# Tokens on the partitions: another layout for the last group's second-layer products, and an earlier read-out of the group ahead

## The chip, the cores and the metric

One core of one Trainium2 chip runs the whole program. The metric is device time of one execution in microseconds (us), the median of several executions.

## The reference

A dynamic convolution over time (7 taps, 8 heads of 24 channels, softmax weights) gives x of 8192 tokens by 192 channels. Two feed-forward layers follow, each 192 to 2048 to 192.

```python
w = exp(weight_gen - max); w = w / (sum(w) + 1e-9)
x = einsum('bshk,bskhg->bshg', w, x_unf)         # 8192 x 192
h = x @ moe_w_in;   x = (maximum(h, 0) ** 2) @ moe_w_out
h = x @ moe2_w_in;  out = (h * sigmoid(1.702 * h)) @ moe2_w_out
```

## The kernel before

**Groups and pairs.** The tokens go through in 16 groups of 512 (four blocks of 128 tokens). For each group and each layer the 2048 hidden channels are taken in 8 *pairs* of two 128-channel chunks. [...] Then PE multiplies `g_hi` and `g_lo` by the output weights into `acc` (PSUM). Every product is thus made of parts: hi times hi, lo times hi, hi times lo, all of type float32r.

**One step of PE** is `both_products(s, b)` (L923): the hidden products of pair `s`, and the output products of pair `b`, two pairs older. All are 64-row products with 512 moving columns. Two of them, one on the lower 64 rows of the array and one on the upper 64, stand side by side. I call such a side-by-side couple a *slot*. `both_products` has 9 slots of hidden products and 10 of output products. The output weights are the stationary operand, the 512 tokens are moving, so `acc[...][:, 0, :]` (*main*, channels 0 to 127) and `acc[...][:, 1, :]` (*rest*, channels 128 to 191 from the hi weights on the first 64 partitions, from their lo part on the other 64) hold channels on the partitions.

**Read-out of a group**, step "out": ScalarE copies the upper half of rest (L585), VectorE transposes main (L722), adds the halves of rest (L724), transposes them (L727), and SyncE's queue stores 24 pieces. Only then may another group write to the same `acc`.

**The order** of all this is written out by hand in `opening`, `a_round` (a loop over groups) and `closing`. `closing` holds the last group (15) in the second layer: its pairs (15,0) to (15,7), and the read-out of group 14 placed among them. Group 14's sums lie in `acc[GELU]`, those of group 15 in `acc[RELU2]`.

**The end.** When no hidden products are left, the last two pairs' output products go by `output_product` (L879): 10 products each of all 128 rows and 512 columns. Then group 15's sums, with channels on the partitions, are copied to SBUF (L730 by VectorE, L588 by ScalarE), turned by PE (`fold_eye`, L1083, plain float32 with 64 moving columns; `ident`, L1087, transposes), copied again (L591, L732) and stored by two DMAs (L634 on ScalarE's queue, L450 on SyncE's).

## Time and profile before

| | |
|---|---|
| median of 3 runs | 1127.06 us (1126.71 to 1128.18) |
| profiled execution, its own time | 1127.48 us |
| its span in the trace | 1125.5 us, so 2.0 us lie around the span |
| PE busy | 1120.2 us, 100% of the span |
| VectorE, ScalarE busy | 719.7 us (64%), 663.8 us (59%) |
| granted TensorE clock | 0.999 of full |

PE is TensorE's matmuls and PEld its weight loads, DVE is VectorE, ACT is ScalarE, SPq and ACTq are DMA issues on the queues of SyncE and ScalarE. A matmul's recorded duration has its streaming time and the way through the array in it, so durations of neighbours overlap: what one costs is the distance between starts.

### The profile page before, as it was taken

What the parts mean: (1) busy time and instruction counts of PE and PEld (TensorE: products, weight loads), DVE (VectorE), ACT (ScalarE), POOL (GpSimd) and SP (SyncE); (2) the same over time, 40 slices, a digit from 0 to 9 for tenths busy, and PEclk for the clock granted to TensorE, in tenths of its full rate; (3) what the DMA queues carried; (4) which work ended last, traced back from release to release, by engine and by line L of the source; (5) the groups of instructions that cost most, each with busy time, mean ns of one, the idle gap of its engine ahead of it and who ended that gap; (6) DMA issues with size and microseconds to landing.
All of it is one profiled execution on the core that took longest, in us unless ns stands there. A gap on an engine that the chain in (4) does not pass through costs nothing.

```text
span 1125.5 us, 25370 instructions
## 1 busy us (share of the span) xinstructions
PE 1120.2 (100%) x9857; PEld 959.7 (85%) x9857; DVE 719.7 (64%) x874; ACT 663.8 (59%) x709; POOL 3.2 (0%) x10
## 2 busy tenths in 40 slices
PE   9999999999999999999999999999999999999998
PEld 8888888888888888888888888888888888888887
DVE  8885684846758467584766847558485685845332
ACT  6874755656565555656555656465655656555543
POOL 1000000000000000000000000000000000000000
PEclk9999999999999999999999999999999999999999
DMA  6410101010010100101001010010101001000001
GB/s 197 153 64 15 46 7 45 14 49 14 6 43 14 49 14 9 43 11 49 14 12 44 7 49 14 17 42 7 46 14 49 13 6 44 14 14 15 1 5 26
DMA packets 78943, 36.46 MB, mean 32 GB/s; under 512 B 58124, under 2 KB 75532, under 8 KB 78792
## 3 DMA queue, kind: packets, MB, share of 16 engines
q1 hardware_dynamic: 78314, 35.55, 11.9%
q10 hardware_dynamic: 606, 0.60, 0.2%
q8 instruction: 15, 0.25, 0.1%
q14 instruction: 8, 0.07, 0.0%
HBM read 24.30 MB, written 6.29 MB: 27 GB/s over the span
## 4 chain that ended last, share of the span: by engine, by line
PE 100%; DVE 0%; issue 0%
PE hidden L933 41%; PE acc L952 20%; PE acc L944 20%; PE acc L948 10%; PE hidden L937 5%; PE hidden L1008 1%; PE acc L1000 1%; PE hidden L834 0%; PE acc L1031 0%; PE acc L888 0%; PE acc L891 0%; PE acc L897 0%; PE acc L896 0%; PE acc L895 0%; PE hidden L1083 0%; DVE first L732 0%
## 5 line engine op out<-in xcount | busy, mean ns | idle before, releaser
L933 PE MATMUL hidden<-xin,win 64*128 64x512 f32 x4064 | 700.3, 386 | 0.0
L944 PE MATMUL acc<-g_hi,wout 64*128 64x512 f32 x2032 | 541.7, 386 | 0.0
L933 PEld LDWEIGHTS hidden<-xin,win 64*128 64x128 f32 x4064 | 483.1, 184 | 66.1
L689 DVE TENSOR_TENSOR g_lo<-gate,g_hi 128x1024 fp32r<-128x1024 f32 x256 | 313.4, 1224 | 231.4 <-ACT g_hi L540 226.6
L944 PEld LDWEIGHTS acc<-g_hi,wout 64*128 64x128 f32 x2032 | 374.0, 184 | 32.9
L952 PE MATMUL acc<-g_lo,wout 64*128 64x512 f32 x1016 | 311.5, 386 | 0.0
L948 PE MATMUL acc<-g_lo,wout 64*128 64x512 f32 x1016 | 311.4, 386 | 0.0
L952 PE MATMUL acc<-g_hi,wout 64*128 64x512 f32 x1016 | 311.3, 386 | 0.0
L523 ACT ACTIVATE first<-hidden 128x1024 f32<-128x1024 f32 x128 | 131.3, 1026 | 199.4 <-PE hidden L933 199.2
L536 ACT ACTIVATE gate<-hidden 128x1024 f32<-128x1024 f32 x128 | 131.1, 1024 | 194.5 <-PE hidden L933 193.4
L948 PEld LDWEIGHTS acc<-g_lo,wout 64*128 64x128 f32 x1016 | 186.9, 184 | 16.8 <-DVE g_lo L689 0.4
L952 PEld LDWEIGHTS acc<-g_hi,wout 64*128 64x128 f32 x1016 | 187.0, 184 | 16.5
L952 PEld LDWEIGHTS acc<-g_lo,wout 64*128 64x128 f32 x1016 | 186.9, 184 | 16.5
L687 DVE CAST g_hi<-gate 128x1024 fp32r<-128x1024 f32 x122 | 84.4, 692 | 125.7 <-ACT gate L533 125.7
L540 ACT ACTIVATE g_hi<-gate 128x1024 fp32r<-128x1024 f32 x128 | 135.7, 1060 | 4.3 <-ACT gate L536 0.2
L533 ACT ACTIVATE gate<-first 128x1024 f32<-128x1024 f32 x127 | 134.6, 1060 | 5.9
L937 PE MATMUL hidden<-xin,tail 64*128 64x512 f32 x508 | 100.8, 386 | 0.0
L325 DVE TENSOR_TENSOR term<-window,probs 128x768 f32<-128x768 f32 x92 | 87.6, 953 | 3.9
L359 DVE TENSOR_TENSOR attn<-attn,term 128x768 f32<-128x768 f32 x88 | 83.6, 950 | 0.0
L937 PEld LDWEIGHTS hidden<-xin,tail 64*128 64x128 f32 x508 | 49.5, 184 | 8.2
L564 ACT ACTIVATE xin<-raw 128x512 fp32r<-128x512 f32 x14 | 8.9, 632 | 35.1 <-DMA raw<-term 35.1
L714 DVE TENSOR_TENSOR xin<-raw,xin 128x512 fp32r<-128x512 f32 x14 | 9.7, 692 | 26.8 <-ACT xin L564 26.8
(105 smaller groups left out, 355.5 us busy)
## 6 DMA issues: line engine op xcount, KB each, us to landing
window<-x SPq DMA_DIRECT2D x14, 960.0 KB, 4.7
out<-work SPq DMA_DIRECT2D x360, 16.0 KB, 1.4
raw<-term SPq DMA_DIRECT2D x336, 16.0 KB, 1.8
work<-moe_w_out SPq DMA_DIRECT2D x8, 384.0 KB, 3.8
probs<-weight_gen SPq DMA_DIRECT2D x1, 1568.0 KB, 10.0
work<-moe_w_in SPq DMA_DIRECT2D x3, 512.0 KB, 4.7
work<-moe_w_in SPq DMA_DIRECT2D x5, 256.0 KB, 4.2
work<-moe_w_in SPq DMA_DIRECT2D x7, 128.0 KB, 4.2
```

Source lines behind the costliest of these rows:

```text
L325: return eng.tensor_tensor(dst.rearrange("p t (h g) -> p t h g", h=H), xs, w.to_broadcast([P, t1 - t0, H, G]), ALU.mult)
L523: nc.scalar.activation(first[:, s.k, :], hidden_of(s), ACT.Relu).then_inc(hidden_taken, 1)
L533: nc.scalar.activation(gate[:, s.k, :], first[:, s.k, :], ACT.Square).then_inc(squared, 1)
L536: nc.scalar.activation(gate[:, s.k, :], hidden_of(s), ACT.Gelu_apprx_sigmoid).then_inc(hidden_taken, 1)
L540: nc.scalar.activation(g_hi[:, s.k, :], gate[:, s.k, :], ACT.Copy).then_inc(hi_done[GELU], 1)
L687: nc.vector.tensor_copy(g_hi[:, s.k, :], gate[:, s.k, :]).then_inc(hi_done[RELU2], 1)
L689: nc.vector.tensor_tensor(g_lo[:, s.k, :], gate[:, s.k, :], g_hi[:, s.k, :], ALU.subtract).then_inc(g_ready, 1)
L933: return nc.tensor.matmul(hidden[:, s.k, chunk, :], w[rows, wi, odd if place else even], xt[rows, xi, :], start=start, stop=stop)
L937: return nc.tensor.matmul(hidden[:, s.k, chunk, :], last_lo[rows, s.j, :], xt[rows, xi, :], start=False, stop=False)
L944: return nc.tensor.matmul(acc[b.acc][:, 0, :], wo[rows, 2 * b.j + c, wcols], g_hi[rows, b.k, c * N:(c + 1) * N], start=start, stop=False)
L948: return nc.tensor.matmul(acc[b.acc][:, 0, :], wo[rows, 2 * b.j + c, 0:P], g_lo[rows, b.k, c * N:(c + 1) * N], start=False, stop=stop)
L952: return nc.tensor.matmul(acc[b.acc][:, 1, :], wo[rows, 2 * b.j + c, P:2 * P], g[rows, b.k, c * N:(c + 1) * N], start=start, stop=stop)
```

## The change

In group 15's second layer the operands of the output products change places. The stationary operand is now 64 (at the end 128) hidden channels by 128 tokens of `g_hi` or `g_lo`, and the output weights are moving. `g_hi` meets 384 columns (192 channels of hi weights and 192 of their lo part, in two halves of a bank), `g_lo` meets 192. Block `t` of 128 tokens has its own bank, `last_sums(t)`, so all four banks of both `acc` are in use, and the sums have tokens on the partitions. For this:

- ScalarE copies the second layer's output weights into the first layer's place (`w_last`) with the columns put in order, in four parts of three copies, behind pairs (14,3) to (14,6).
- PE runs `last_products` in place of `both_products` for b = (15,0) to (15,5), and `output_last` for (15,6) and (15,7). For the last pair, blocks 2 and 3 go into banks of `hidden` (`apart`, all of 192 columns).
- Since group 15 now needs `acc[GELU]` too, the read-out of group 14 stands ahead of pair (15,1) on ScalarE and VectorE, where it stood behind it. PE waits for it ahead of block 1 of b = (15,0).
- The x of group 15's second layer is written with its columns in the order of tokens (`taken`, `placed`, in the step "split").
- Copies to SBUF, `fold_eye`, transposes and second copies at the end go. In their place ScalarE copies each block's lo half and VectorE adds the hi half to it (twice for blocks 2 and 3), and three DMAs store: blocks 0 and 1 (ScalarE's queue), 2 (the same), 3 (SyncE's).

```diff
@@ closing
-    steps += [pair(i + 1, n + 12 + p, p % 2, p, GELU, x=RELU2, acc=RELU2) for p in range(2)]
+    steps += [pair(i + 1, n + 12, 0, 0, GELU, x=RELU2, acc=RELU2)]
     steps += [other("out", i, after=n + 11)]
-    steps += [pair(i + 1, n + 14 + p, p % 2, p + 2, GELU, x=RELU2, acc=RELU2) for p in range(6)]
+    steps += [pair(i + 1, n + 13 + p, (p + 1) % 2, p + 1, GELU, x=RELU2, acc=RELU2) for p in range(7)]
@@ SyncE
-            sp.wait_ge(upper_out, 1)
-            sp.dma_start(last_dram[:, 2:4, :], last_tokens[:, 2:4, :]).then_inc(out_done, 16)
+            sp.wait_ge(token_out, 6)
+            sp.dma_start(last_dram[:, 3, :], last_tokens[:, 3, :]).then_inc(out_done, 16)
@@ places
+        def last_sums(t):
+            return acc[GELU if t % 2 else RELU2][:, t // 2, 0:2 * D]
+        def final_sums(t):
+            return hidden[:, 0, t - 2, 0:D]
@@ ScalarE
                 elif s.what == "last":
+                    for m, t in enumerate((2, 3, 0, 1)):
+                        if m == 0:
+                            act.wait_ge(g_used, s.after)
+                        if m >= 2:
+                            act.wait_ge(tokens_summed, t + 1)
+                        nc.scalar.activation(last_low[:, t, :], last_sums(t)[:, D:2 * D],
+                                             ACT.Copy).then_inc(low_copied, 1)
...
+            def last_weights(part):
+                rows = slice(4 * part, 4 * part + 4)
+                src, dst = wout[GELU][:, rows, :], w_last[:, rows, :]
+                act.wait_ge(g_used, FIRST_N + 16 * ROUNDS + 4)
+                nc.scalar.activation(dst[:, :, 0:D], src[:, :, 0:D], ACT.Copy).then_inc(w_last_in, 1)
+                nc.scalar.activation(dst[:, :, D:D + P], src[:, :, 2 * P:2 * D], ACT.Copy).then_inc(w_last_in, 1)
+                nc.scalar.activation(dst[:, :, D + P:2 * D], src[:, :, D:2 * P], ACT.Copy).then_inc(w_last_in, 1)
             for s in closing(ROUNDS):
                 do(s)
-            act.wait_ge(lower_out, 1)
+                if s.what == "pair" and s.layer == GELU and s.g == GROUPS - 2 and 3 <= s.j < 7:
+                    last_weights(s.j - 3)
+            act.wait_ge(token_out, 4)
             act.dma_start(last_dram[:, 0:2, :], last_tokens[:, 0:2, :]).then_inc(out_done, 16)
+            act.wait_ge(token_out, 5)
+            act.dma_start(last_dram[:, 2, :], last_tokens[:, 2, :]).then_inc(out_done, 16)
@@ VectorE
                 elif s.what == "last":
+                    for m, t in enumerate((2, 3, 0, 1)):
+                        dve.wait_ge(low_copied, m + 1)
+                        to = last_tokens if t < 2 else last_most
+                        nc.vector.tensor_tensor(to[:, t, :], last_sums(t)[:, 0:D], last_low[:, t, :],
+                                                ALU.add).then_inc(token_out, 1)
+                    for t in range(2, TG):
+                        dve.wait_ge(tokens_summed, t + 1)
+                        dve.wait_ge(token_out, t - 1)
+                        nc.vector.tensor_tensor(last_tokens[:, t, :], final_sums(t), last_most[:, t, :],
+                                                ALU.add).then_inc(token_out, 1)
@@ PE, the last two pairs
+            def by_tokens(b, t, g, stop=False):
+                for c in range(2):
+                    src = g[:, b.k, c * N + P * t:c * N + P * t + P]
+                    n = 2 * D if g is g_hi else D
+                    last = nc.tensor.matmul(last_sums(t)[:, 0:n], src, w_last[:, 2 * b.j + c, 0:n], start=False,
+                                            stop=stop and c == 1)
+                return last
+            def apart(b, t, g):
+                for c in range(2):
+                    src = g[:, b.k, c * N + P * t:c * N + P * t + P]
+                    last = nc.tensor.matmul(final_sums(t), src, w_last[:, 2 * b.j + c, 0:D],
+                                            start=g is g_hi and c == 0, stop=g is g_lo and c == 1)
+                    if g is g_hi:
+                        nc.tensor.matmul(final_sums(t), src, w_last[:, 2 * b.j + c, D:2 * D], start=False, stop=False)
+                return last
+            def output_last(s):
+                end = s.j == PAIRS - 1
                 pe.wait_ge(hi_done[s.layer], in_layer(s))
+                for t in range(TG):
+                    if end and t >= 2:
+                        apart(s, t, g_hi)
+                        apart(s, t, g_lo).then_inc(tokens_summed, 1)
+                    else:
+                        by_tokens(s, t, g_hi)
+                        if t == 0:
+                            pe.wait_ge(g_ready, s.n + 1)
+                        last = by_tokens(s, t, g_lo, stop=end or t >= 2)
+                        if end:
+                            last.then_inc(tokens_summed, 1)
+                if not end:
+                    last.then_inc(g_used, 1)
@@ PE, b = (15,0) to (15,5); hidden_half and hidden_tail as in both_products
+            def last_products(s, b):
+                def pair_of_streams(t_low, t_high, g, start=False):
+                    n = 2 * D if g is g_hi else D
+                    for c in range(2):
+                        for rows, t in ((low, t_low), (high, t_high)):
+                            last = nc.tensor.matmul(last_sums(t)[:, 0:n], g[rows, b.k, c * N + P * t:c * N + P * t + P],
+                                                    w_last[rows, 2 * b.j + c, 0:n], start=start and c == 0, stop=False)
+                    return last
+                for m in range(4):
+                    hidden_half(low, 0, m, start=m == 0)
+                    hidden_half(high, 1, m, start=m == 0)
+                hidden_tail(low, 0, X_REST)
+                hidden_tail(high, 1, X_TWIN).then_inc(tile_done, 1)
+                output_free(b, False)
+                pe.wait_ge(w_last_in, 3 * (b.j // 2 + 1))
+                pe.wait_ge(g_used, b.n)
+                pe.wait_ge(hi_done[b.layer], in_layer(b))
+                for t in range(2):
+                    if begin and t == 1:
+                        pe.wait_ge(out_turned, GROUPS - 1)
+                        pe.wait_ge(out_summed, GROUPS)
+                    pair_of_streams(t, 2 + t, g_hi, start=begin)
+                    if t == 0:
+                        pe.wait_ge(g_ready, b.n + 1)
+                    last = pair_of_streams(t, 2 + t, g_lo)
+                last.then_inc(tile_done, 1)
+                pe.wait_ge(tile_done, 2 * b.n + 1)
+                for m in range(4):
+                    hidden_half(high, 0, m, stop=m == 3)
+                    last = hidden_half(low, 1, m, stop=m == 3)
+                last.then_inc(hidden_done, 1)
+                pe.wait_ge(tile_done, 2 * b.n + 2)
+                for t in range(2):
+                    pair_of_streams(2 + t, t, g_hi)
+                    last = pair_of_streams(2 + t, t, g_lo)
+                last.then_inc(g_used, 1)
```

On PE, one step of group 15 stood as follows before (b = (15,1); a row is an instruction or a run of alike ones, two instructions to a slot; `acc` has the sums, `hidden` the next pair's products):

```order
L933 MATMUL hidden<-xin,win 128x512 x7
L937 MATMUL hidden<-xin,tail 128x512 x2
L944 MATMUL acc<-g_hi,wout 128x512 [waits hi_done1,g_used,piece_lo]
L952 MATMUL acc<-g_hi,wout 128x512
L944 MATMUL acc<-g_hi,wout 128x512
L952 MATMUL acc<-g_hi,wout 128x512
L944 MATMUL acc<-g_hi,wout 128x512 [waits tile_done]
L933 MATMUL hidden<-xin,win 128x512
```

The same step, with the change, on PE in full:

```order
L1060 MATMUL hidden<-xin,win 128x512 [waits hidden_taken]
L1060 MATMUL hidden<-xin,win 128x512 x7
L1064 MATMUL hidden<-xin,tail 128x512 x2
L1071 MATMUL acc<-wout,g_hi 128x384 [waits g_used,hi_done1,w_last_in,piece_lo]
L1071 MATMUL acc<-wout,g_hi 128x384 x3
L1071 MATMUL acc<-wout,g_lo 128x192 [waits g_ready]
L1071 MATMUL acc<-wout,g_lo 128x192 x3
L1071 MATMUL acc<-wout,g_hi 128x384 x4
L1071 MATMUL acc<-wout,g_lo 128x192 x4
L1060 MATMUL hidden<-xin,win 128x512 [waits tile_done]
L1060 MATMUL hidden<-xin,win 128x512 x7
L1071 MATMUL acc<-wout,g_hi 128x384 [waits tile_done]
```

Behind its last row come 3 more of 384 columns, 4 of 192, 4 of 384 and 4 of 192. So 20 output products of 512 columns have become 16 of 384 and 16 of 192, and the remaining 8 hidden products stand together instead of among them.

On ScalarE, the rows from the work of pair (15,0) to that of (15,1), before (L585 is the read-out of group 14):

```order
L536 ACTIVATE gate<-hidden 128x1024 [waits g_ready,hidden_done]
L540 ACTIVATE g_hi<-gate 128x1024 [waits g_used,hidden_taken]
L536 ACTIVATE gate<-hidden 128x1024 [waits g_ready,hidden_done]
L540 ACTIVATE g_hi<-gate 128x1024 [waits g_used,hidden_taken]
L585 ACTIVATE work<-acc 64x512 [waits out_summed,g_used]
```

The same with the change:

```order
L552 ACTIVATE gate<-hidden 128x1024 [waits g_ready,hidden_done]
L556 ACTIVATE g_hi<-gate 128x1024 [waits g_used,hidden_taken]
L601 ACTIVATE work<-acc 64x512 [waits out_summed,g_used]
L552 ACTIVATE gate<-hidden 128x1024 [waits g_ready,hidden_done]
L556 ACTIVATE g_hi<-gate 128x1024 [waits g_used,hidden_taken]
```

The copy L585 (now L601) moved ahead of pair (15,1), and its wait for `g_used` with it.

## Rows read from the trace of the kernel before

**Rows 1.** The page, busy time, share of the span and instructions of each engine.

```profile
PE 1120.2 (100%) x9857; PEld 959.7 (85%) x9857; DVE 719.7 (64%) x874; ACT 663.8 (59%) x709; POOL 3.2 (0%) x10
```

**Rows 2.** The chain that ended last, from 1119 us: start, us, what.

```profile
1119.99 0.84 PE hidden L1083 x8
...
1121.37 0.56 DVE first L732
```

**Rows 3.** Timeline of PE: start, us, instruction; two steps of group 15.

```profile
1088.98 0.39 PE L948 MATMUL acc<-g_lo,wout 64*128 64x512 f32 x1
1089.20 1.08 PE L933 MATMUL hidden<-xin,win 64*128 64x512 f32 x8
...
1093.51 1.08 PE L933 MATMUL hidden<-xin,win 64*128 64x512 f32 x8
```

**Rows 4.** Timeline from 1110 us, all engines: the last two pairs, the end.

```profile
1114.82 0.39 PE L948 MATMUL acc<-g_lo,wout 64*128 64x512 f32 x1
1115.14 0.73 PE L888 MATMUL acc<-g_hi,wout 128*128 128x512 f32 x2
...
1116.48 1.22 DVE L689 TENSOR_TENSOR g_lo<-gate,g_hi 128x1024 fp32r<-128x1024 f32 x1 [3.08 <-ACT g_hi L540]
...
1119.60 0.39 PE L897 MATMUL acc<-g_lo,wout 128*128 128x512 f32 x1
...
1121.67 0.39 ACTq L634 DMA_DIRECT2D out<-first  x1
1121.96 0.35 SPq L450 DMA_DIRECT2D out<-first  x1
```

**Rows 5.** Timeline from 20 us: PE restarts after a wait for g_lo.

```profile
20.93 0.18 PEld L948 LDWEIGHTS acc<-g_lo,wout 64*128 64x128 f32 x1 [0.39 <-DVE g_lo L689]
20.93 0.49 PE L948 MATMUL acc<-g_lo,wout 64*128 64x512 f32 x1
20.93 0.18 PEld L952 LDWEIGHTS acc<-g_lo,wout 64*128 64x128 f32 x1
...
21.03 0.19 PEld L948 LDWEIGHTS acc<-g_lo,wout 64*128 64x128 f32 x1
```

**Rows 6.** Timeline from 0 us: float32 transposes of 128 moving columns.

```profile
11.70 1.75 PEld L1000 LDWEIGHTS acc<-ident,first 128*128 128x128 f32 x16
```

**Rows 7.** Timeline of ACT, idle time ahead of an instruction in brackets.

```profile
1064.06 1.06 ACT L540 ACTIVATE g_hi<-gate 128x1024 fp32r<-128x1024 f32 x1
1066.96 1.03 ACT L536 ACTIVATE gate<-hidden 128x1024 f32<-128x1024 f32 x1 [1.83 <-PE hidden L933]
...
1088.49 1.03 ACT L536 ACTIVATE gate<-hidden 128x1024 f32<-128x1024 f32 x1 [2.19 <-PE hidden L933]
...
1090.63 0.59 ACT L585 ACTIVATE work<-acc 64x512 f32<-64x512 f32 x1
```

**Rows 8.** Timeline of DVE: the read-out of group 14.

```profile
1091.78 0.71 DVE L722 STREAM_TRANSPOSE work<-acc 128x512 f32<-128x512 f32 x1
...
1092.41 0.64 DVE L724 TENSOR_TENSOR work<-acc,work 64x512 f32<-64x512 f32 x1
```

**Rows 9.** Groups by shape: busy us, mean ns of one.

```profile
L298 ACT ACTIVATE wout<-work 128x768 fp32r<-128x768 f32 x8 | 6.6, 831 | 0.0
L298 ACT ACTIVATE win<-work 128x512 fp32r<-128x512 f32 x4 | 2.4, 628 | 6.0 <-DMA work<-moe_w_in 6.0
...
L548 ACT ACTIVATE xin<-acc 128x256 fp32r<-128x256 f32 x1 | 0.4, 383 | 1.0 <-PE acc L1000 1.0
...
L643 DVE TENSOR_TENSOR probs<-probs,stat 128x224 f32<-128x224 f32 x3 | 1.2, 391 | 0.1
```

**Rows 10.** DMA issues, 1085 to 1126 us: KB each, median us from issue to landing.

```profile
out<-work SPq DMA_DIRECT2D x24, 16.0 KB, 1.5
out<-first ACTq DMA_DIRECT2D x1, 192.0 KB, 2.3
out<-first SPq DMA_DIRECT2D x1, 192.0 KB, 3.1
```

More of the change, by code:

```diff
@@ L882, in output_product @@
+            def output_last(s):
                 end = s.j == PAIRS - 1
-                main, rest2 = acc[s.acc][:, 0, :], acc[s.acc][:, 1, :]
-                chunks = [(wout[s.layer][:, 2 * s.j + c, :], g_hi[:, s.k, c * N:(c + 1) * N],
-                           g_lo[:, s.k, c * N:(c + 1) * N]) for c in range(2)]
                 pe.wait_ge(hi_done[s.layer], in_layer(s))
-                for w, hi, lo in chunks:
-                    nc.tensor.matmul(rest2, w[:, P:2 * P], hi, start=False, stop=False)
@@ L889, in output_product @@
-                pe.wait_ge(g_ready, s.n + 1)
-                for c, (w, hi, lo) in enumerate(chunks):
-                    last = nc.tensor.matmul(rest2, w[:, P:2 * P], lo, start=False, stop=end and c == 1)
-                if end:
-                    last.then_inc(rest_summed, 1)
-                for c, (w, hi, lo) in enumerate(chunks):
-                    nc.tensor.matmul(main, w[:, 0:P], hi, start=False, stop=False)
-                    nc.tensor.matmul(main, w[:, 2 * P:], hi, start=False, stop=False)
-                    last = nc.tensor.matmul(main, w[:, 0:P], lo, start=False, stop=end and c == 1)
@@ L1074, in _ @@
                 run(a_round(i), behind_round(i))
-            for s in run(closing(ROUNDS), behind_round(ROUNDS)):
-                output_free(s, False)
-                output_product(s)
-            pe.wait_ge(consts, 3)
-            pe.wait_ge(rest_copied, 1)
-            for t in range(TG):
-                nc.tensor.matmul(hidden[:, t // 2, t % 2, P:D], last_rest[:, t * P:t * P + P], fold_eye[:],
-                                 start=True, stop=True)
-            pe.wait_ge(main_copied, 1)
-            for t in range(TG):
-                last = nc.tensor.matmul(hidden[:, t // 2, t % 2, 0:P], last_main[:, t * P:t * P + P], ident[:],
-                                        is_transpose=True, start=True, stop=True)
-                if t % 2:
-                    last.then_inc(tokens_summed, 1)
+            left = run(closing(ROUNDS), behind_round(ROUNDS))
+            for b in left:
+                output_last(b)
 _INS = ["x", "weight_gen", "moe_w_in", "moe_w_out", "moe2_w_in", "moe2_w_out"]
```

63 lines of the change are left out of this document (35 added, 28 removed).

## The prediction

> **What bounds the kernel now.** I began with the busy times of the page: PE works 100% of the span, VectorE and ScalarE about 60% [rows 1]. So two things can change the time: what PE has to do, and what lies behind its last product. Then I read the chain of work that ended last: near the end it is PE without a gap, then the turning products L1083, and one copy by VectorE [rows 2]. Then the timeline of PE in group 15, for the price of a slot. Two steps start 4.31 us apart (1089.20 and 1093.51), and a step has 19 slots: 0.227 us for a slot of 512 columns [rows 3]. At 2.4 GHz 512 columns stream in 0.213, so 0.0135 is overhead. In the last two pairs, whose products take all 128 rows, the second starts at 1115.14 + 0.73 - 0.39 = 1115.48 and the twentieth at 1119.60, 18 distances of 0.229 [rows 4]. Last, I read which waits end late on ScalarE and VectorE. ScalarE idles about 2 us of every step until hidden products are there [rows 7]: both engines follow PE, with time to spare.
>
> **Output products of group 15.** Removed: 6 x 10 slots of 0.227 and 20 of 0.229, together 18.20 us. Added: 60 slots of 384 columns (6 x 8, then 8, then 4) and 72 of 192 (6 x 8, 8, 4, and 12 from `apart`). A slot of 384 streams in 0.160, with overhead 0.1735 (0.176 at full rows): 48 x 0.1735 + 12 x 0.176 = 10.44. For a slot of 192 the trace has no row, and streaming would give 0.080 + 0.0135 = 0.0935. But each product brings a new stationary operand of 128 columns. Its load is hidden under a slot of 0.227, and may not be under a short one. Two places show how fast loads follow one another. After a wait PE starts loads at 20.93 for both halves of the rows at once, and the next load of the lower half at 21.03 [rows 5]: 0.10, and the two halves load side by side. The 8 passes of 64 columns of L1083, whose streaming would take 0.03 each, come 0.84 / 8 = 0.105 apart [rows 2]. I take 0.105: 72 x 0.105 = 7.56. Together 18.00, so PE gains 0.2 us. The bounds of this term: with 0.0935 it gains 1.0. From above the nearest rows give three prices. Float32 transposes of 128 columns come 1.75 / 16 = 0.109 apart, 0.85 ns a column [rows 6]; a slot of 192 at that rate costs 0.164, and the term is +4.0. Loads are recorded with 0.18 each [rows 5]; if none could start before the one ahead had ended, every slot of either kind would cost 0.18, 132 x 0.18 = 23.8, or +5.6. And by the column, L1083's passes cost 1.64 ns, 0.315 for 192: +14.9. I stay near the low end, since rows 5 show the very type of operand (float32r, 64 rows) loading at 0.10.
>
> The Trainium skill bears on this ("TensorE: Matmul & The Clock Gate", section "Back-to-back issue gap"): a sustained stream of load and product pairs runs at about 81 ns each at 128 columns. This trace's shortest distance is the 0.105 above, and the measurement decides; by the page a slot of 192 would be set by streaming, and the sum would be 0.8 us lower.
>
> **Read-out of group 14, moved by one pair.** Its start hangs on the last product of (14,7), whose record ends at 1088.98 + 0.39 = 1089.37 [rows 3]. VectorE now starts L722's work at about 1089.41, and L724's follows 0.63 later and takes 0.64 [rows 8]: sums read at 1090.68. ScalarE's copy (0.59 [rows 7]) is ready at 1090.0, in time. PE comes to block 1 at 1089.20 + 5 x 0.227 + 2 x 0.1735 + 2 x 0.105 = 1090.89, with its load at 1090.79. That is 0.1 us behind the read-out: cost nothing, and no more than 0.2 if it slips. Behind the waiting copy on ScalarE stands pair (15,1)'s work. It started at 1088.49, and will start at 1090.0 and have `g_hi` at 1092.1; VectorE's `g_lo` follows at 1093.4. PE asks for them at 1093.5 + 1.1 = 1094.6, so the cover is 1.2 us. The 24 stores on SyncE's queue start some 2 us earlier, with nothing behind them but the last store.
>
> **Weight copies on ScalarE.** Four times 0.83 + 0.63 + 0.38 = 1.84 us, by the copies of the same numbers of elements [rows 9]. The first set starts behind `g_hi` of (14,3), at 1064.06 + 1.06 = 1065.12, and ends at 1066.96, just when the next pair's work started; it fills its 1.83 of idle time, the others have 2.19 [rows 7]. Cost nothing: PE needs that pair's `g_hi` a step later. The reordered columns in "split" touch 5 instructions whose result is due some 16 us later; also nothing.
>
> **The end.** Before, the last product starts at 1119.60 and has streamed at 1119.81, and SyncE's queue issues the last store at 1121.96 [rows 4]: 2.15 us for turning and copies. After: the way through the array 0.39 - 0.21 = 0.18, the step to VectorE 0.02, one addition of 128x192, 0.37 from the 0.39 of 128x224 [rows 9], and 0.03 to the issue (L732 ends at 1121.93 [rows 2], the issue is at 1121.96). That is 0.60, a gain of 1.55. The four copies and other additions lie beside the last pair's products, if they keep up: the addition for block 2 is released one block (6 x 0.105 = 0.63) ahead of that for block 3, and takes 0.37. `g_lo` of pair (15,7) is made from 1116.48 to 1117.70 [rows 4]. The last hidden products stood in slot 15 of 19 (3.40 us into the step), and now have 9 x 0.227 + 4 x 0.1735 + 4 x 0.105 = 3.16 ahead of their end, so `g_lo` comes 0.2 to 0.4 earlier. PE asks for it at about 1117.6: 0.2 us of cover, and any lateness goes straight into the time.
>
> **The last store.** Before, 192 KB took 3.1 us from issue to landing, beside another 192 KB, which took 2.3; stores of 16 KB take 1.5 [rows 10]. Now the last has 96 KB, with 96 KB issued a little ahead of it. Between 1.5 and 3.1 I take 2.4, nearest to the 192 KB that went first: a gain of 0.7 (bounds 0 and 1.6).
>
> **Sum.** -0.2 (PE) - 1.55 (end) - 0.7 (store) = -2.45 us. Against the profiled execution's own 1127.48 (span 1125.5 and 2.0 around it) this is 1125.0. That execution is 0.4 above the median of the runs shown, so I forecast 1124.9, 0.2% below. What a measurement can tell from no change is about 0.2%, here 2.25 us, or 1124.8: the forecast stands on that line.
>
> **Rivals.**
> - *Short slots cost more.* The mechanism that turns the result: 72 slots of 192 columns are set by something slower than 0.105. The gain of 2.45 is used up once a slot costs 0.105 + 2.45 / 72 = 0.139. At 0.164 to 0.18 the time is 1124.9 + 4.2 to 5.8, about 1130. For it: recorded loads of 0.18, and 0.85 ns a column in rows 6, the rows nearest in length. Against it: rows 5. Chance 0.09. At 1.64 ns a column it is 1140; only for it: the shortest passes of the trace cost as much as ones twice as long. Chance 0.09.
> - *Issue.* A slot of the first six steps has two instructions. The trace never shows two in less than 0.227. Were this a bound, the 96 slots that replace 60 would all cost 0.227, 21.8 for 13.4 us: 1133. Against it: in rows 5 two loads start in the same 10 ns, and the queue can run ahead through hidden slots. Chance 0.07, with a third of it for a mild form. The Trainium skill's rule here (same page, section "What happens when you issue a matmul") is 62 ns for a MATMUL decoded by the sequencer's program; that would be 0.124 for a short slot of two, an estimate of +0.9 us.
> - *The end gives little.* PE's term is as I say, but ScalarE and VectorE trail behind the last pair, or the last store takes the full 3.1 us. Worth 0.7 to 1.5: about 1126. Chance 0.07.
>
> **How the numbers follow.** The forecast's case has 0.68, with its own range 1123.7 (PE gains 1.0) to 1125.9 (slot 0.11, store 2.9), split by the line at 1124.8 into 0.36 faster and 0.32 within 0.2%. To the latter come 0.07 and the mild 0.02: 0.41. Slower: 0.09 + 0.09 + 0.05 = 0.23. The range leaves out 1133, 1140 and a little below: 1123.5 to 1130.5.
>
> **What would show it.** Steps of group 15 starting about 4.27 us apart, short slots 0.105 apart; block 1 of (15,0) without idle time ahead of it; 0.6 us from PE's last streaming to SyncE's issue; landing in 2.4 us. The prediction is wrong if steps are 4.5 us or longer, or if PE waits for `g_lo` of (15,7).

## The result: 2.6 us faster, and the profile after

| | before | after |
|---|---|---|
| median | 1127.41 us (1126.71 to 1128.59, 13 runs) | 1124.81 us (1124.52 to 1126.20, 13 runs) |
| ratio | | 0.9975, 95% interval 0.9968 to 0.9983 |
| span of the profiled execution | 1125.5 us | 1123.0 us, granted clock 1.0 |

The page of the changed kernel, span and busy times:

```profile
span 1123.0 us, 25546 instructions
PE 1119.1 (100%) x9933; PEld 989.7 (88%) x9933; DVE 720.5 (64%) x878; ACT 671.0 (60%) x723; POOL 2.9 (0%) x9
```

PE is still busy for all of the span [rows 1]. So the 2.5 us of the span can only have come from what PE does and from what lies behind it. About 0.2 us more lie outside the span: the median execution takes about 2.0 us longer than its span before and 1.8 after. The prediction took 2.0 for both, and the runs don't show where the difference comes from. PE's timeline of the changed kernel, parts of its first two steps of group 15 and the start of the third:

```profile
1089.06 1.08 PE L1060 MATMUL hidden<-xin,win 64*128 64x512 f32 x8
1089.97 0.40 PE L1064 MATMUL hidden<-xin,tail 64*128 64x512 f32 x2
...
1093.43 1.14 PE L1060 MATMUL hidden<-xin,win 64*128 64x512 f32 x8
1094.39 0.41 PE L1064 MATMUL hidden<-xin,tail 64*128 64x512 f32 x2
1094.61 0.53 PE L1071 MATMUL acc<-wout,g_hi 64*128 64x384 f32 x4
1094.96 0.38 PE L1071 MATMUL acc<-wout,g_lo 64*128 64x192 f32 x4
1095.16 0.56 PE L1071 MATMUL acc<-wout,g_hi 64*128 64x384 f32 x4
1095.54 0.39 PE L1071 MATMUL acc<-wout,g_lo 64*128 64x192 f32 x4
1095.74 1.14 PE L1060 MATMUL hidden<-xin,win 64*128 64x512 f32 x8
...
1097.81 1.14 PE L1060 MATMUL hidden<-xin,win 64*128 64x512 f32 x8
```

Three things are to be read here. The steps start at 1089.06, 1093.43 and 1097.81: 4.37 to 4.38 us each, where it had been 4.31 [rows 3] and 4.27 was predicted. A block is two long and two short slots. The one behind hidden slots takes 0.55 us (1094.61 to 1095.16), the one behind another block 0.58 (1095.16 to 1095.74), where 2 x 0.1735 + 2 x 0.105 would be 0.557. In single records the second block goes 0.200, 0.174, 0.089, 0.110: it is the long slot behind two short ones that is dear. And the four hidden slots that open a step take 0.91 us in the first step (1089.06 to 1089.97), four times the 0.227 of before, but 0.96 in the next (1093.43 to 1094.39).

The end of the changed kernel, in the chain that ended last, and then as ScalarE, VectorE and the two queues show it in the timeline:

```profile
1120.03 0.12 PE hidden L932
1120.14 0.11 PE hidden L935
1120.25 0.24 PE hidden L932 x2
1120.49 0.02 issue
1120.51 0.36 DVE first L768
```

```profile
1118.02 0.90 ACT L608 ACTIVATE first<-acc 128x192 f32<-128x192 f32 x3 [1.35 <-PE acc L923]
1118.38 0.62 DVE L763 TENSOR_TENSOR gate<-acc,first 128x192 f32<-128x192 f32 x2 [0.45 <-ACT first L608]
...
1119.53 0.36 DVE L763 TENSOR_TENSOR first<-acc,first 128x192 f32<-128x192 f32 x1 [0.22 <-ACT first L608]
1120.90 0.35 SPq L448 DMA_DIRECT2D out<-first  x1
```

Behind PE's last product stand one addition of 0.36 us and the issue at 1120.90, where a transpose and a copy stood before [rows 2]. The stores, in the view of DMA issues from 1085 us on (KB each, us from issue to landing):

```profile
out<-first ACTq DMA_DIRECT2D x1, 192.0 KB, 1.9
out<-first ACTq DMA_DIRECT2D x1, 96.0 KB, 1.8
out<-first SPq DMA_DIRECT2D x1, 96.0 KB, 1.6
```

The last store lands in 1.6 us, where it had taken 3.1 [rows 10]. The difference between the two traces, stretch by stretch (ends and starts of single records, finer than the grouped rows):

| stretch | before | after | difference | predicted |
|---|---|---|---|---|
| start of group 15's steps | 1089.20 | 1089.06 | -0.14 | 0 |
| to the first product of all 128 rows | 25.94 | 26.39 | +0.45 | -0.2 with the next row |
| to the end of the last output product's record | 4.85 | 5.03 | +0.18 | |
| to the issue of the last store | 1.97 | 0.43 | -1.54 | -1.55 |
| to the end of the span | 3.55 | 2.06 | -1.49 | -0.7 |

The first row differs from profile to profile, between 1088.9 and 1090.0 in the kernels of this study, and says nothing of the change. The rest is the result: PE +0.6, the end -1.5, the store -1.5.

### The profile page after: what moved, and what is told of

The parts are those of the page before. It is cut to its first block, busy times and chain, and to the rows that moved or that the text cites. A ratio compares the mean times of both kernels' runs of the same rounds, so it can differ in the third digit from the quotient of the medians.

```text
span 1123.0 us, 25546 instructions
## 1 busy us (share of the span) xinstructions
PE 1119.1 (100%) x9933; PEld 989.7 (88%) x9933; DVE 720.5 (64%) x878; ACT 671.0 (60%) x723; POOL 2.9 (0%) x9
## 4 chain that ended last, share of the span: by engine, by line
PE 99%; DVE 0%; DMA 0%; issue 0%; ACT 0%; DVEq 0%; SPq 0%
PE hidden L990 40%; PE acc L1009 20%; PE acc L1001 20%; PE acc L1005 10%; PE hidden L994 5%; PE acc L1071 1%; PE hidden L1060 1%; PE acc L1112 0%; PE hidden L872 0%; PE acc L923 0%; DMA probs<-weight_gen 0%; PE acc L1143 0%; PE hidden L1064 0%; PE hidden L932 0%; DVE term L323 0%
## 5 line engine op out<-in xcount | busy, mean ns | idle before, releaser
L990 PE MATMUL hidden<-xin,win 64*128 64x512 f32 x3968 | 685.2, 386 | 0.0
L1001 PE MATMUL acc<-g_hi,wout 64*128 64x512 f32 x1984 | 528.8, 386 | 0.0
L1001 PEld LDWEIGHTS acc<-g_hi,wout 64*128 64x128 f32 x1984 | 364.7, 184 | 26.6
L1005 PE MATMUL acc<-g_lo,wout 64*128 64x512 f32 x992 | 304.2, 386 | 0.0
L1009 PE MATMUL acc<-g_lo,wout 64*128 64x512 f32 x992 | 304.1, 386 | 0.0
L1009 PE MATMUL acc<-g_hi,wout 64*128 64x512 f32 x992 | 303.9, 386 | 0.0
L1005 PEld LDWEIGHTS acc<-g_lo,wout 64*128 64x128 f32 x992 | 182.4, 184 | 13.7 <-DVE g_lo L720 0.6
L1009 PEld LDWEIGHTS acc<-g_hi,wout 64*128 64x128 f32 x992 | 182.5, 184 | 13.2
L1009 PEld LDWEIGHTS acc<-g_lo,wout 64*128 64x128 f32 x992 | 182.4, 184 | 13.1
```

What stands on the lines that cost most here:

```text
L990: return nc.tensor.matmul(hidden[:, s.k, chunk, :], w[rows, wi, odd if place else even], xt[rows, xi, :], start=start, stop=stop)
L1001: return nc.tensor.matmul(acc[b.acc][:, 0, :], wo[rows, 2 * b.j + c, wcols], g_hi[rows, b.k, c * N:(c + 1) * N], start=start, stop=False)
L1005: return nc.tensor.matmul(acc[b.acc][:, 0, :], wo[rows, 2 * b.j + c, 0:P], g_lo[rows, b.k, c * N:(c + 1) * N], start=False, stop=stop)
L1009: return nc.tensor.matmul(acc[b.acc][:, 1, :], wo[rows, 2 * b.j + c, P:2 * P], g[rows, b.k, c * N:(c + 1) * N], start=start, stop=stop)
```

## The experiments

There are twelve kernels, in three series (names with a, b1 to b4, and b5 with c). Each series has its own median of the kernel before (1127.5, 1127.4 and 1127.6 us). The theories were, for PE: (A) a short slot is paced by the load of its 128-column operand; (B) something else, columns, issue or the change of lengths; for the hidden slots: the skew of the two streams, or the mixture of lengths; for the store: size, or company. As a reminder, `g_hi` is `gate` rounded to float32r, and `g_lo` is the remainder that VectorE makes.

**1. `a1_late`: the wait for the read-out moved behind the hidden slots.**

```diff
+                pair_of_streams(0, 2, g_hi, start=begin)
+                last = pair_of_streams(0, 2, g_lo)
...
+                if begin:
+                    pe.wait_ge(out_turned, GROUPS - 1)
+                    pe.wait_ge(out_summed, GROUPS)
+                    pair_of_streams(1, 3, g_hi, start=True)
```

> The changed kernel with one edit: in the first step (b = (15,0)) block 1 and its wait for the read-out of group 14 come behind the four hidden slots that end the step's hidden products, about 0.9 us later, so that PE finds the read-out long done. In the changed kernel the product behind that wait has a record 0.043 us longer than its likes in later steps, the distance in start between the two halves of the rows goes from 0.017 to 0.03 us there and stays, and hidden slots cost 0.231 to 0.236 us from then on, where they cost 0.227 before. Theory A (skew): the wait sets the halves apart and the wider distance makes every later 512-column slot dearer. Then the distance stays at 0.017, hidden slots go back to 0.227, a step takes 4.32 us instead of 4.38, and the time falls by 0.3 to 0.4 us. Theory B (short slots): the dearer hidden slots come from the slots of 192 columns ahead of them. Then they stay at 0.231 to 0.236, a step stays at 4.38, and only 0.04 us are gained.

Measured: 1124.86 us, ratio 0.9976 [0.9966, 0.9985]. The stretch from the step's start to the first full-row product is 0.08 us shorter than in the changed kernel. The two streams now start within 0.004 us of one another for all of group 15, instead of 0.03. Yet PE's timeline shows the hidden slots hardly cheaper: the four that start at 1090.69 are followed by the next block at 1091.63, 0.94 us.

So the wait cost 0.04 to 0.08 us, and the skew isn't what makes the hidden slots dear: that theory fell.

**2. `a2_wide`: `g_lo` meets 384 columns too,** so that 60 short slots become long ones.

```diff
-                    n = 2 * D if g is g_hi else D
+                    n = 2 * D
```

> The changed kernel with g_lo, too, multiplied by all 384 columns of the weights in the six steps and in the last pairs' 384-column form (it adds the tiny products lo times lo to the sums), so that no slot of 192 columns is left but those of the last pair's blocks 2 and 3. 60 slots go from 192 to 384 columns. Theory load: a slot of 192 costs 0.112 us, set by the load of the next stationary operand, and one of 384 costs 0.174: +0.062 each, +3.7 us. Theory column: the 192-column slots cost what they do by streaming, 0.0935, and the rest of the loss lies elsewhere: +0.080 each, +4.8 us. On the dear hidden slots: if short slots make them dear (theory B) they go back to 0.227 here and 9 slots a step give back 0.05 us, some 0.3 in all; if the wait's skew does (theory A), they stay dear.

Measured: 1128.63 us, ratio 1.0008 [0.9999, 1.0018], 3.8 us over the changed kernel: 0.064 for each of the 60 slots. PE's timeline of one step:

```profile
1094.77 1.10 PE L1060 MATMUL hidden<-xin,win 64*128 64x512 f32 x8
...
1096.29 0.53 PE L1071 MATMUL acc<-wout,g_lo 64*128 64x384 f32 x4
1096.64 0.52 PE L1071 MATMUL acc<-wout,g_hi 64*128 64x384 f32 x4
1096.99 0.52 PE L1071 MATMUL acc<-wout,g_lo 64*128 64x384 f32 x4
1097.34 1.10 PE L1060 MATMUL hidden<-xin,win 64*128 64x512 f32 x8
1098.26 0.53 PE L1071 MATMUL acc<-wout,g_hi 64*128 64x384 f32 x4
```

Two slots of 384 columns take 0.35 (1096.64 to 1096.99), 0.175 each. 0.175 - 0.064 gives 0.111 for the slot of 192 that one of them replaces, with all that the short slot costs its neighbours. The four hidden slots still take 0.92 (1097.34 to 1098.26), so short slots are not needed to make them a little dearer.

**3. `a3_256`: `g_lo` meets 256 columns.**

```diff
-                    n = 2 * D if g is g_hi else D
+                    n = 2 * D if g is g_hi else 2 * P
```

> The changed kernel with g_lo multiplied by 256 columns instead of 192 in the same 60 slots (it adds lo times lo for 64 channels). Theory load floor: a slot of 192 is set by the load of the next operand at 0.111 us; a slot of 256 streams in 0.107 plus 0.0135, so 0.120: +0.009 each, +0.5 us for 64 columns more. Theory column: the slot costs by its columns, and 64 columns more cost 0.027 each, +1.6 us. If the 384-column slot that follows two short ones also loses its excess of 0.024 (its load is then hidden), the rise is nearer to 0.2 us.

Measured: 1125.28 us, ratio 0.9981 [0.9971, 0.9990], 0.5 us over the changed kernel, steps of 4.41. Sixty-four more columns, 0.027 us of streaming, cost 0.008 a slot; the 256-column slots stand 0.116 to 0.125 apart. From 192 to 256 the price is nearly flat, from 256 to 384 (0.056 a slot against `a2_wide`) it is that of the columns. The hidden slots are cheap again here:

```profile
1095.93 1.13 PE L1060 MATMUL hidden<-xin,win 64*128 64x512 f32 x8
1096.84 0.57 PE L1071 MATMUL acc<-wout,g_hi 64*128 64x384 f32 x4
```

Four of them take 0.91, the old 0.227 each, although slots of 512, 384 and 256 columns follow one another throughout and the two streams are 0.02 to 0.07 us apart.

**4. `b5_lo128`: `g_lo` meets 128 columns** in those 60 slots.

```diff
-                    n = 2 * D if g is g_hi else D
+                    n = 2 * D if g is g_hi else P
```

> The changed kernel, but the 60 short slots with tokens on the partitions multiply g_lo by the first 128 columns of a block only instead of by 192 (this leaves out the low stream's high-weight part for channels 128 to 191 in those blocks). Theory A, the weight load of 128 columns paces a short slot: the slot stays at 0.111 us, the step at 4.37 to 4.38 us, and the time within 0.3 us of the changed kernel's. Theory B, the columns pace it (64 columns fewer, 0.027 us each by the long slots): the steps get 8 x 0.027 = 0.2 us shorter, the time 1.6 us shorter.

Measured: 1124.97 us, ratio 0.9978 [0.9969, 0.9987]; the changed kernel of the same series 1124.79. PE's timeline:

```profile
1093.65 1.20 PE L1060 MATMUL hidden<-xin,win 64*128 64x512 f32 x8
...
1095.38 0.61 PE L1071 MATMUL acc<-wout,g_hi 64*128 64x384 f32 x4
1095.78 0.38 PE L1071 MATMUL acc<-wout,g_lo 64*128 64x128 f32 x4
1095.95 1.19 PE L1060 MATMUL hidden<-xin,win 64*128 64x512 f32 x8
...
1098.03 0.49 PE L1060 MATMUL hidden<-xin,win 64*128 64x512 f32 x2
```

The step is 4.38 (1093.65 to 1098.03), the block 0.57 (1095.38 to 1095.95): a third of the columns taken away, and nothing gained. The columns don't set this slot. In single records the two short slots of a block start 0.060 us apart here and 0.087 to 0.095 in the changed kernel, and the next slot follows 0.108 to 0.111 later in both. What the fewer columns save comes back in the long slot behind: 0.228 for 384 columns instead of 0.200, 0.285 for a hidden slot instead of 0.255. So the time isn't lost in the short slot alone, but wherever the next load comes too late.

Nor does the number of instructions set it: two products pass in 0.060, and a slot of two 64-row products costs the same 0.111 as the single full-row products at the end of the program, which the chain shows 0.11 apart. What short slots of both kinds share is one load of 128 columns. No run loads fewer, so that the price goes by the columns of the load, and isn't fixed for each load, is not shown. The Trainium skill gives a time for such a load ("TensorE: Matmul & The Clock Gate", section "LDWEIGHTS (loading the stationary operand)"): the number of its columns divided by 1.2, in ns, whatever the number of rows; for 128 columns this gives an estimate of 0.107 us. The distance of 0.111 agrees within 0.004.

**5. `b1_moved`: the kernel before with only the earlier read-out and the weight copies** (the copies are made, and PE doesn't use them).

```diff
-    steps += [pair(i + 1, n + 12 + p, p % 2, p, GELU, x=RELU2, acc=RELU2) for p in range(2)]
+    steps += [pair(i + 1, n + 12, 0, 0, GELU, x=RELU2, acc=RELU2)]
...
+                if s.what == "pair" and s.layer == GELU and s.g == GROUPS - 2 and 3 <= s.j < 7:
+                    last_weights(s.j - 3)
```

> The kernel before with two side parts of the change and nothing else: the read-out of group 14 one pair earlier on ScalarE and VectorE, and the twelve copies of the output weights into the first layer's place (nobody reads them here). Theory cover: both are hidden, PE's steps in group 15 stay 4.31 us apart and the time is that of before within 0.1 us. Rival: ScalarE's queue, filled by copies and by the wait at its head, delays g_hi or the taking of hidden products, and PE idles by some tenths of a microsecond in one of the steps.

Measured: 1127.45 us, ratio 1.0001 [0.9991, 1.0010], steps of 4.31. ScalarE's timeline behind pair (14,3):

```profile
1064.97 0.83 ACT L638 ACTIVATE wout<-wout 128x768 fp32r<-128x768 f32 x1
1065.71 0.61 ACT L639 ACTIVATE wout<-wout 128x512 fp32r<-128x512 f32 x1
1066.23 0.40 ACT L640 ACTIVATE wout<-wout 128x256 fp32r<-128x256 f32 x1
1066.91 1.03 ACT L537 ACTIVATE gate<-hidden 128x1024 f32<-128x1024 f32 x1 [0.28 <-PE hidden L946]
```

The copies fit into ScalarE's idle time with 0.28 us left over. Both moves cost nothing, as predicted, and the hidden slots stay at 0.227: neither the earlier read-out nor the copies make them dear.

**6. `b2_bite`: the same, and PE waits for the read-out** behind the seventh slot of (15,0).

```diff
+                if begin and b.layer == GELU and isinstance(b.g, int) and b.g == GROUPS - 1:
+                    pe.wait_ge(out_turned, GROUPS - 1)
+                    pe.wait_ge(out_summed, GROUPS)
```

> The kernel before with the earlier read-out and the weight copies, and with PE waiting for the end of that read-out in the first step (b = (15,0)) behind its seventh slot, where it comes about 0.1 us too early. The order of PE's products, all of 512 columns, is unchanged. Theory disturbance: a single short wait puts PE into the state of dear slots, 0.231 to 0.236 us, that the changed kernel shows throughout group 15; then many of the 512-column slots behind the wait cost that, up to 100 of them, for +0.3 to 0.8 us. Theory mixture: the dear slots need slots of other lengths around them in every step; then slots return to 0.227 within a few, and the time rises by the wait alone, about 0.1 us.

Measured: 1127.46 us, ratio 1.0001 [0.9991, 1.0011]. PE's timeline around the wait:

```profile
1090.83 0.39 PE L957 MATMUL acc<-g_hi,wout 64*128 64x512 f32 x1
1091.13 0.46 PE L957 MATMUL acc<-g_hi,wout 64*128 64x512 f32 x1
...
1091.67 0.39 PE L961 MATMUL acc<-g_lo,wout 64*128 64x512 f32 x1
1091.91 0.38 PE L961 MATMUL acc<-g_lo,wout 64*128 64x512 f32 x1
```

The distance of 0.30 from 1090.83 to 1091.13 and one of 0.31 behind it, in place of 0.227, are the wait, 0.15 us in all. Then come eight slots 0.224 to 0.236 apart (1091.67 to 1091.91 is one), 0.04 us dearer together, and from 1093.29 on they are back at 0.227. Meanwhile the distance between the two streams falls from 0.034 to 0.017 us. Four slots of 0.228 to 0.236 come once more from 1095.33 on, with no wait near them. So slots can get dearer by up to 0.009 us for a while in a stream without any short slot.

Neither theory of the hidden slots is left whole. Skew fell with run 1, where the streams are 0.004 apart and the slots dear. Mixture doesn't hold as it stands either: in run 3 the lengths are mixed as much, and the slots cost 0.227. What the traces do show is that the first hidden slot behind short ones is the dearest: 0.253 to 0.256 us in the changed kernel, 0.283 to 0.287 with 128 columns (run 4), 0.229 where there is no short slot (run 2). This is the late load of run 4 again. Why the others of a run cost 0.224 to 0.236 is open.

**7. `a4_merged`: blocks 2 and 3 stored together,** 192 KB in one.

```diff
-            sp.dma_start(last_dram[:, 3, :], last_tokens[:, 3, :]).then_inc(out_done, 16)
+            sp.dma_start(last_dram[:, 2:4, :], last_tokens[:, 2:4, :]).then_inc(out_done, 16)
```

> The changed kernel with blocks 2 and 3 stored by one DMA of 192 KB on SyncE's queue when both are ready, in place of two of 96 KB. The end from the last issue to the last landing was 3.1 us in the kernel before and is 1.6 in the changed one. Theory size: what counts is what the last store carries; with 192 KB it lands after about 2.0 to 2.3 us, and the time rises by 0.4 to 0.7 us. Theory company: the 3.1 us of before came from the other 192 KB issued 0.29 us ahead; here the other store is issued 0.98 us ahead, so the landing stays near 1.9, the value of the store of 192 KB that goes first now: +0.3. Theory fixed cost: size does not matter, 1.6, no change.

Measured: 1125.19 us, ratio 0.9979 [0.9969, 0.9988], 0.4 over the changed kernel. From issue to the end of the span 2.30 us instead of 2.06. The DMA issues:

```profile
out<-first ACTq DMA_DIRECT2D x1, 192.0 KB, 1.9
out<-first SPq DMA_DIRECT2D x1, 192.0 KB, 1.9
```

Double the size costs 0.24 us of landing (1.89 instead of 1.65). The 3.1 of before is not a matter of size.

**8. `b4_together`: the same two stores of 192 KB, both issued at the end.**

```diff
-            act.wait_ge(token_out, 4)
+            act.wait_ge(token_out, 6)
```

> The changed kernel with two stores of 192 KB, both waiting for the very last addition, one on each queue: the stores of the kernel before behind the new computation. In the kernel before the last landed 3.1 us after its issue; with one store of 192 KB issued 0.97 us behind the other it was 1.9, with 96 KB 1.6. Theory company: the two stores share the 16 DMA engines and the later one waits; the last lands after 2.6 to 3.1 us, and the time rises by 1.0 to 1.5 us over the changed kernel. Theory end of program: something else made 3.1 of it in the kernel before; then it lands after 1.9 to 2.1, +0.3 to 0.5 us.

Measured: 1125.70 us, ratio 0.9984 [0.9975, 0.9994], 0.9 over the changed kernel; both were issued at 1120.75, and 2.82 us later the span ended.

```profile
out<-first SPq DMA_DIRECT2D x1, 192.0 KB, 2.2
out<-first ACTq DMA_DIRECT2D x1, 192.0 KB, 2.4
```

Both stores count on one semaphore, so the 2.4, by which all had landed, is the sure figure of the two. With the same bytes and the same last store as in `a4_merged`, company costs 0.5 us. It makes 2.4, not 3.1.

**9. `c2_oldstores`: the kernel before, its end cut finer.** Four copies of 128x192 in place of two of 128x384, and stores of 192, 96 and 96 KB.

```diff
-            sp.dma_start(last_dram[:, 2:4, :], last_tokens[:, 2:4, :]).then_inc(out_done, 16)
+            sp.dma_start(last_dram[:, 0:2, :], last_tokens[:, 0:2, :]).then_inc(out_done, 16)
+            sp.wait_ge(upper_out, 2)
+            sp.dma_start(last_dram[:, 3, :], last_tokens[:, 3, :]).then_inc(out_done, 16)
...
+            act.dma_start(last_dram[:, 2, :], last_tokens[:, 2, :]).then_inc(out_done, 16)
```

> The kernel before with only its end cut finer: the second layer stays with output channels on the partitions to the last, and its four transposed blocks of 128 tokens are copied out one by one (ScalarE blocks 0 and 2, VectorE blocks 1 and 3), with the stores as 192 KB (blocks 0 and 1, SyncE) and twice 96 KB (blocks 2 and 3). Theory A, the end's gain comes from smaller and earlier stores: the last landing falls from 3.1 to 1.6-2.2 us and the last issue comes 0 to 0.3 us earlier, together 0.9 to 1.8 us of the 2.6 us gain, without the new layout. Theory B, the gain needs the token layout, since what was long was the way from the last streaming product to the last issue (2.15 us, transposes and copies): at most 0.5 us. The transposes stay, so Theory A's part is the landing alone.

Measured: 1127.62 us, ratio 1.0003 [0.9994, 1.0012]: no gain, and Theory A of this run fell. The three stores were issued at 1121.31, 1121.35 and 1121.71:

```profile
out<-first SPq DMA_DIRECT2D x1, 192.0 KB, 2.1
out<-first ACTq DMA_DIRECT2D x1, 96.0 KB, 2.3
out<-first SPq DMA_DIRECT2D x1, 96.0 KB, 2.9
```

A last store of 96 KB lands in 2.9 us here and in 1.6 in the changed kernel. It is issued 0.36 us behind the one ahead and 0.40 behind the first, instead of 0.56 and 0.98. But nearness alone doesn't do this: in `b3_noapart` (run 11) the same three sizes are issued with 0.42 and 0.32 us between them, and the last lands in 1.8; in `b4_together` everything goes at once and lands in 2.4. The share of the 16 DMA engines that is busy shows what is different. The last two numbers of a row are this share and the GB/s (the one ahead of them is the granted clock of a PE that is done, of no account here). First the kernel before, then `b4_together`:

```profile
1123.60:1124.00 0.40, 0.00 (x0) 0.00 (x0) 0.00 (x0) 0.00 (x0) 0.00 (x0) 0.50 0.17 50
1124.00:1124.40 0.40, 0.00 (x0) 0.00 (x0) 0.00 (x0) 0.00 (x0) 0.00 (x0) 0.50 0.06 23
```

```profile
1122.30:1122.70 0.40, 0.00 (x0) 0.00 (x0) 0.00 (x0) 0.00 (x0) 0.00 (x0) 0.50 0.96 342
1122.70:1123.10 0.40, 0.00 (x0) 0.00 (x0) 0.00 (x0) 0.00 (x0) 0.00 (x0) 0.50 0.04 12
```

In the kernel before, all but one engine are done by 1123.83, and one engine of 16, a share of 0.06, works on until 1124.66, its packets 0.06 us apart. In `b4_together` all finish together. The view of the DMAs from 1121 us on has one packet in the kernel before that isn't of the stores:

```profile
q14 instruction: 1, 0.01, 0.4%
```

It carries 8 KB of instructions, from 1123.03 to 1123.34. Every one of the four profiles with the old end (before, `b1_moved`, `b2_bite`, `c2_oldstores`) has such a packet beside its last stores, of 0.3 to 0.8 us, and one engine that lags behind the others; none of the ten with the new end has either, and the last instruction packet of the changed kernel starts at 1110.34. In the first three the engine lags by 0.8, 0.6 and 0.4 us, and the landings of 3.14, 2.92 and 2.73 without this lag are all 2.3. That the packet holds the engine up fits in every profile, but no run moves the packet alone, so it is not proved; nor is it known why the new end has none.

**10. `c1_best`: `a1_late` with the last store split in halves** of 64 partitions, on both queues.

```diff
-            sp.dma_start(last_dram[:, 3, :], last_tokens[:, 3, :]).then_inc(out_done, 16)
+            sp.dma_start(last_dram[0:HALF, 3, :], last_tokens[0:HALF, 3, :]).then_inc(out_done, 16)
...
+            act.dma_start(last_dram[HALF:P, 3, :], last_tokens[HALF:P, 3, :]).then_inc(out_done, 16)
```

> The changed kernel with two small edits: the second block of the first step of group 15, and the wait in front of it, come behind that step's hidden rows (measured alone before: 0.08 us in the trace), and the last 96 KB store is issued as two halves of 64 partitions, one on SyncE's and one on ScalarE's queue. If the landing follows the size of the store, 1.6 goes to about 1.5 us; if it is a fixed latency, it stays at 1.6. Time 0.1 to 0.2 us below the changed kernel's in the first case, 0 to 0.1 in the second; neither is more than the spread of a median.

Measured: 1125.56 us, ratio 0.9984 [0.9975, 0.9993], 0.8 slower than the changed kernel of the same series. Neither of the two cases expected:

```profile
out<-first SPq DMA_DIRECT2D x1, 48.0 KB, 1.9
out<-first ACTq DMA_DIRECT2D x1, 48.0 KB, 2.2
```

Half the size and twice the number, issued 0.01 us apart, land 0.3 to 0.6 later than one store of 96 KB; issue to end is 2.60 instead of 2.06. That is company again, 0.5 us of it. The rest of the difference between the two traces lies ahead of group 15, whose steps start at 1089.45 instead of 1089.09, as they differ from profile to profile. But the medians of eleven runs each differ by 0.8 too, so some 0.3 us of it stay unexplained.

**11. `b3_noapart`: the last pair's blocks 2 and 3 in the ordinary form,** without `apart`.

```diff
-                    if end and t >= 2:
-                        apart(s, t, g_hi)
-                        apart(s, t, g_lo).then_inc(tokens_summed, 1)
-                    else:
-                        by_tokens(s, t, g_hi)
+                    by_tokens(s, t, g_hi)
```

> The changed kernel with the last pair's blocks 2 and 3 made like all others (2 slots of 384 columns and 2 of 192 a block, into the block's own bank) in place of 6 of 192 in a bank apart. Each block's lo half is then copied by ScalarE and added by VectorE only after its last product. PE has 2 x (6 x 0.111 - 2 x 0.176 - 2 x 0.111) = 0.18 us less to do. At the end stands a ScalarE copy of 0.33 with its step to VectorE more. So +0.17 to 0.25 us on balance; if instead the copies and additions queue up behind one another, +0.5.

Measured: 1125.28 us, ratio 0.9981 [0.9971, 0.9990]. PE is done 0.2 us sooner by the length of its work, and the way from its last record to the issue is 0.79 instead of 0.43. From the start of group 15's steps to the end of the span it is 34.18 us instead of 33.90, so `apart` earns its four slots, with 0.3 us in the trace and 0.5 in the medians. Of the 0.3, 0.13 are in the landing: the last store is issued 0.32 us behind another and lands in 1.8 us instead of 1.65.

**12. `c3_again`: the changed kernel a second time.**

> The changed kernel again, beside the three others on the same chip: 1124.8 us, ratio 0.9975 to the kernel before.

Measured: 1124.79 us, ratio 0.9977 [0.9968, 0.9986]; issue to end 2.07, landing 1.7. It repeats. No version of this study is faster than the changed kernel by what can be told apart.

## Why the prediction came out, step by step

The time was forecast at 1124.9 and measured at 1124.81. But two terms were off by about 0.8 us each, with opposite signs, and the agreement to 0.1 us is partly luck. The base has a share in it: from the median of 1127.06 shown, the sum of 2.45 leads to 1124.6, and 1124.9 was a choice towards the profiled execution. Thirteen runs put the kernel before at 1127.41, so that the gain was 2.60, of which 0.2 lie outside the span.

- **PE's products: mis-sized.** Predicted -0.2, measured +0.6. The mechanism, a load of 128 columns that paces the short slot, was the right one (runs 2, 3 and 4), but its price was read from the wrong row. 0.84 / 8 in [rows 2] is a mean over eight distances. The first of them is 0.055 (its operand, it seems, was loaded ahead; the trace doesn't tell), six are 0.110 to 0.112, and the last, to a product of 128 columns, is 0.124. A mean over a burst that begins with a cheap piece isn't the price of a further piece. 72 x 0.0065 is 0.47 of the 0.8; long slots at 0.175 instead of 0.1735 add 0.1. The 0.10 between two loads in [rows 5] was a distance at the start of a burst too. The Trainium skill's 81 ns ("TensorE: Matmul & The Clock Gate", section "Back-to-back issue gap") is for 128 columns in a sustained stream, which no run here has; the nearest, the twelve products of 192 columns at the end, stand 0.110 to 0.114 apart.
- **Hidden slots: a term that was missing.** I changed only the output slots, and took the 54 hidden slots of group 15 at their old 0.227. They took 12.78 us where they had taken 12.24. Some 0.3 us of that stand in the first slots behind short ones, and are the late load once more, already counted in the 0.111. The other 0.2 are slots of 0.224 to 0.236, whose cause is open (runs 1, 2, 3 and 6).
- **Read-out of group 14: right, with a margin that was too thin.** Predicted: done at 1090.68, and 0.1 us ahead of PE. VectorE's addition is recorded to 1090.58, and PE still waited 0.04 us: the product behind the wait has a record of 0.398 us where the same one in later steps has 0.355. The bound of 0.2 held, and moving the wait away brought 0.08 (run 1). The read-out moved without the new layout costs nothing (run 5).
- **Weight copies: right.** 0.27 us of idle time remain behind the first set where I had worked out none, since neighbouring operations of ScalarE overlap by about 0.1 us. ScalarE's `g_hi` and VectorE's `g_lo` of (15,7) were in time as well, but `g_lo` only just: VectorE's record ends at 1117.94, and PE's load of it starts at 1118.03, a cover of 0.1 where 0.2 was predicted. With the longer steps it came 0.2 us later than before, not earlier.
- **The end: right.** -1.54 for -1.55. Record end to VectorE 0.02, addition 0.36, issue 0.03.
- **The last store: mis-sized.** 2.4 us were predicted between bounds of 1.5 and 3.1, and it landed in 1.6. I took the size as what counts, and the neighbour issued ahead of it as a burden. Size is worth 0.24 (run 7). Company is worth 0.4 to 0.5 (run 8, and 2.3 against 1.89 for the old end without its lag), and a store issued 0.56 us ahead is not yet company. The rest, 0.8 of the 3.14, is the one DMA engine that lagged behind the other fifteen beside an instruction packet (run 9). I had not looked for it, and it isn't a price of the store. The three make 1.5. Three profiles with the old end landed in 3.1, 2.9 and 2.7, with 3.55, 3.32 and 3.13 us from issue to end, as this lag was longer or shorter.
- **The rivals.** Short slots at 0.139 or more: no, 0.111. Issue: no; in run 4 and at the end of the program one and two products a slot cost the same, and a slot of two 64-row products is followed by the next in 0.060 us in run 4, less than the 0.124 that the Trainium skill's 62 ns a product (same page, section "What happens when you issue a matmul") would make of it. The end gives little: no.

## What to carry to other kernels

When products get shorter, price them by the load of their operand: at 128 and 192 moving columns a float32r product with its own 128-column operand cost 0.111 us, and the narrower one gained nothing. Read a price from the distances inside a burst, not from its total, since the first piece can be prepaid. At the end of a program, let the results finish one after another and store each as it comes; splitting the last store over two queues made it land later. And when a last store is slow, look at the share of the DMA engines before you blame its size or its neighbours: a single lagging engine, and a packet of instructions beside the stores, show there.

## What the runs showed of the hardware that I had not expected

- A slot of one load of 128 columns and 128 or 192 moving columns costs 0.111 us, 256 columns 0.116 to 0.125, 384 columns 0.175, 512 columns 0.227. The 0.111 counts what the late load costs the long slot behind, 0.025 us at 192 columns and 0.055 at 128. Two 64-row loads for the two halves of the array share the 0.111.
- After a wait of 0.15 us in an otherwise steady stream, eight slots cost 0.224 to 0.236 us instead of 0.227, 0.04 more together.
- In four profiles of four with the old end, a packet of 8 KB of instructions moved beside the last stores, and one of the 16 DMA engines finished 0.4 to 0.8 us behind the others (share 0.06, 23 GB/s); in ten of ten with the new end there was neither.
- Last stores, issue to landing: 96 KB 1.6 to 1.7 us with 0.56 us to the one ahead; 192 KB 1.9 with 0.98 us; two of 192 KB at once 2.2 and 2.4; two of 48 KB at once 1.9 and 2.2; 96 KB 0.32 us behind another 1.8. With the lagging engine: 96 KB 2.9, 192 KB 2.7 to 3.1. The Trainium skill gives a fixed part of about 2.0 us and 436 KB a microsecond for a DMA of GpSimd's ("DMA: Bandwidth & Descriptors", section "Anatomy of one DMA — SWDGE (gpsimd) path"), an estimate of 2.2 us for 96 KB; on the queues of SyncE and ScalarE the stores here were faster when alone and slower in company.
